# Splitting the down tiles and x slices ahead of the up quads in the step before a change of x

## The chip, the cores and the metric

One NeuronCore of a Trainium2 chip runs the whole program. The metric is device time in microseconds of one execution. The kernel before took 1399.39 us, the median of 3 runs (1398.55 to 1400.17).

## The reference, cut to what matters

Three networks run in a row: an attention over 2 x 768 tokens, a gated feed-forward layer, and a mixture of 8 experts with a Sinkhorn-normalised gate.

```python
attn_out = _attn_ref(q, k, v, n_global, n_local)       # 2 x 8 heads x 768 x 64
x = attn_out.transpose(0, 2, 1, 3).reshape(1536, 512)

h = x @ w_in                                           # 1536 x 512 @ 512 x 2048
x = (h * (1.0 / (1.0 + np.exp(-h)))) @ w_out           # @ 2048 x 512

P = mixture weights of exp(x @ w_gate)                 # 1536 x 8, 8 Sinkhorn rounds
for e in range(8):
    h = np.maximum(x @ w1[e], 0.0)                     # 512 x 1024
    out += P[:, e:e + 1] * (h @ w2[e])                 # 1024 x 512
```

## The kernel before, in words

After the attention the work is a list of 20 **steps** (`blocks`). A step is one block of the hidden layer (1024 hidden features) for one half `c` of the tokens (768 of them). Steps 0 and 1 are the two halves of the feed-forward layer's hidden features for the first tokens, steps 2 and 3 the same for the second tokens, steps 4 to 11 are the eight experts for the first tokens, and steps 12 to 19 the eight experts for the second. So x changes at the start of steps 0, 2, 4 and 12 (`turns`), and the three steps ahead of a change, other than the first, are steps 1, 3 and 11.

**The up phase of a step.** The 512 x 1024 up product is cut into 4 **quads** (2 x 2 blocks of weights and of x each), and each quad is computed with seven products P1 to P7 in place of eight (a Strassen-like form), which wants seven combinations of the four weight blocks and seven of x. Each product is done three times with operands split into a high and a low part (`up_h`, `up_l`, `xc_h`, `xc_l`), so TensorE issues 42 matmuls for a quad (`multiply`, L662).

**The down phase of a step.** Eight **down tiles** (numbered 0 to 7 here; 128 hidden features x 512) are multiplied with the hidden values into six or eight PSUM banks (`down`, L724 for steps 0 to 3, L727 for the experts). A tile takes 24 matmuls of 384 columns in steps 0 to 3, and 18 of 512 columns in expert steps. In the last tile, products P1 and P5 of the next step's first quad are put in. TensorE waits for each tile with `pe.wait_ge(down_ready, tile + 1)`.

**Where the operands come from.** SyncE (SP) issues all weight loads on one queue, in a written order. The raw buffers are two deep for either kind: the up quads (`up_raw`, 512 KB each) and the down tiles (`down_raw`, 256 KB each). `next_up(quad)` waits until the quad that is two earlier is fully split; `next_down(tile)` waits until the tile that is two earlier is split. GpSimd (POOL) adds up three further combinations of each loaded quad (`sum_up`, L471, L472, L474, L476). ScalarE (ACT) then casts raw to high (`split_up` L898, `split_down` L908, `split_x` L918), and VectorE (DVE) subtracts to get the low part (L1241 for a quad's three pieces, L1246 for a down tile, L1264 for a slice of x). A quad's first piece needs only the load, its second and third wait for POOL's four adds. The split buffers are three deep for quads and four for down tiles.

**What sets the order around the change.** Each engine works through its own list. In the down phase the lists of ACT and DVE are `down_work(s)`. In a step ahead of a change of x, DVE makes four differences of x (`combine_x`, L1257), then both engines split slices 0 to 6 of x, the next step's quads 0, 1 and 2 (called Q0, Q1 and Q2 below, Q3 being its last), and the down tiles 4 to 7 of the present step. In the kernel before this stretch is:

```python
                    for j in range(DOWN_BUFS, FT):
                        if turn is not None:
                            for slot in ((2, 3), (4, 5), (6,), ())[j - DOWN_BUFS]:
                                split_x(turn, slot)
                        split_down(s * FT + j)
                        if j < DOWN_BUFS + 2:
                            for piece in range(len(PIECES)):
                                split_up((s + 1) * FP + 1 + j - DOWN_BUFS, piece)
```

That is: slices 2 and 3, tile 4, Q1, slices 4 and 5, tile 5, Q2, slice 6, tile 6, tile 7. SP's list at the same place is Q2, tile 6, Q3, tile 7, the following step's Q0 and then the next step's first tiles.

Of the kernel before, what the change touches and what calls it, by code (L numbers as in the profile page):

```python
# [22 lines left out]
DOWN_BUFS = 4  # L23
# [6 lines left out]
def mixture_kernel(nc, qT, kT, v, n_global, n_local, w_up, w_down, w_gate, out):  # L30
# [11 lines left out]
    FT = FB // P  # L42
# [11 lines left out]
    with ExitStack() as whole:  # L54
# [205 lines left out]
        turns = [s for s in range(STEPS) if s == 0 or blocks[s][0] != blocks[s - 1][0]]  # L260
# [27 lines left out]
        def acc(c, t):  # L288
            return x_sb[:, 2 * (t // 3):2 * (t // 3) + 2, c * S + t % 3 * (DM // 2):c * S + (t % 3 + 1) * (DM // 2)]
# [10 lines left out]
        def x_slot(c, slot):  # L300
            return x_quarter(c, *X_RAW_SLOT[slot]) if slot in X_RAW_SLOT else x_sum(X_SUM_OF[slot])

        with nc.Block() as block:
            @block.sync
            def _(sp):
# [18 lines left out]
                def load_up(quad):  # L324
                    blk, i = blocks[quad // FP][1], quad % FP
                    sp.dma_start(up_raw[:, quad % RAWS, 0:4, :, :].rearrange("p s k f -> p (s k f)"),
                                 w_up[blk, i]).then_inc(up_in[quad % RAWS], 16)

                def load_down(tile):
                    blk, f = blocks[tile // FT][1], down_order[tile % FT]  # L330
                    sp.dma_start(down_raw[:, tile % RAWS, :],
                                 w_down[blk, f * P:(f + 1) * P, :]).then_inc(down_in[tile % RAWS], 16)
# [42 lines left out]
                def next_up(quad):  # L375
                    if quad < QUADS:
                        sp.wait_ge(up_ready, len(PIECES) * (quad - RAWS + 1))
                        load_up(quad)

                def next_down(tile):  # L380
                    if tile < STEPS * FT:
                        sp.wait_ge(down_ready, tile - RAWS + 1)
                        load_down(tile)

                for s in range(STEPS):
                    c, blk = blocks[s]
                    quad, tile = s * FP, s * FT
                    if s == 0:
                        next_up(quad + 2)
                    next_down(tile + 2)  # L390
                    next_down(tile + 3)
                    if s == 0:
                        next_up(quad + 3)
                    next_down(tile + 4)
                    next_down(tile + 5)
                    if s == 0:
                        next_up(quad + 4)
                    next_up(quad + 5)
                    for j in range(3):
                        next_up(quad + 6 + j)  # L400
                        next_down(tile + 6 + j)
                    next_down(tile + 9)
                    if blk == NBLK - 1:
                        for t in range(QB):
                            sp.wait_ge(acc_ready, outs_before[s] + t + 1)
                            sp.dma_start(out[(c * QB + t) * P:(c * QB + t + 1) * P, :].rearrange("p (k d) -> p k d", k=2),
                                         acc(c, t)).then_inc(stored, 16)
# [417 lines left out]
            def _(act):  # L825
# [63 lines left out]
                def split_up(quad, piece):  # L889
                    if quad >= QUADS:  # L890
                        return
                    lo, hi = PIECES[piece]
                    act.wait_ge(up_in[quad % RAWS], 16 * (quad // RAWS) + 16)
                    if quad >= UP_BUFS:
                        act.wait_ge(product, made[quad - UP_BUFS, "P4"])
                    if piece:
                        act.wait_ge(up_summed, 4 * quad + 4)
                    nc.scalar.copy(up_h[quad % UP_BUFS][:, lo:hi, :, :], up_raw[:, quad % RAWS, lo:hi, :, :]).then_inc(up_h_ready, 1)  # L898

                def split_down(tile):  # L900
                    act.wait_ge(down_in[tile % RAWS], 16 * (tile // RAWS) + 16)
                    if tile >= DOWN_BUFS:
                        before_s, before_j = divmod(tile - DOWN_BUFS, FT)
                        if before_j == FT - 1:
                            act.wait_ge(down_done, outs_before[before_s + 1])
                        else:
                            act.wait_ge(down_used, before_s * (FT - 1) + before_j + 1)
                    nc.scalar.copy(down_h[:, tile % DOWN_BUFS, :], down_raw[:, tile % RAWS, :]).then_inc(down_h_ready, 1)  # L908
# [70 lines left out]
                def hidden22(s, i):  # L979
                    act.wait_ge(summed, 2 * (s * FP + i) + 2)  # L980
                    hidden(s, i, 2, parts[:, C22, :], parts[:, C22, :], i + FP, 1)

                def hidden21(s, i):
                    act.wait_ge(product, made[s * FP + i, "P4"])
                    hidden(s, i, 3, d_ps[:, 0:HALF], parts[:, V21, :], i + FP, 0)
# [47 lines left out]
                def down_work(s):  # L1033
                    hidden22(s, FP - 1)
                    split_up((s + 1) * FP, 0)
                    hidden21(s, FP - 1)
                    turn = turns.index(s + 1) if s + 1 in turns else None
                    if turn is not None:
                        split_x(turn, 0)
                    split_up((s + 1) * FP, 1)  # L1040
                    if turn is not None:
                        split_x(turn, 1)
                    split_up((s + 1) * FP, 2)
                    for j in range(DOWN_BUFS, FT):
                        if turn is not None:
                            for slot in ((2, 3), (4, 5), (6,), ())[j - DOWN_BUFS]:
                                split_x(turn, slot)
                        split_down(s * FT + j)
                        if j < DOWN_BUFS + 2:
                            for piece in range(len(PIECES)):  # L1050
                                split_up((s + 1) * FP + 1 + j - DOWN_BUFS, piece)
# [42 lines left out]
            def _(dve):  # L1094
# [149 lines left out]
                def split_down(tile):  # L1244
                    dve.wait_ge(down_h_ready, tile + 1)
                    nc.vector.tensor_tensor(down_l[:, tile % DOWN_BUFS, :], down_raw[:, tile % RAWS, :],  # L1246
                                            down_h[:, tile % DOWN_BUFS, :].bitcast(F32), ALU.subtract).then_inc(down_ready, 1)
# [13 lines left out]
                def split_x(n, slot):  # L1261
                    c = blocks[turns[n]][0]
                    dve.wait_ge(xc_h_ready, SLOTS * n + slot + 1)
                    nc.vector.tensor_tensor(xc_l[slot][:], x_slot(c, slot), xc_h[slot][:].bitcast(F32),  # L1264
                                            ALU.subtract).then_inc(xc_ready, 1)
# [30 lines left out]
                def hidden22(s, i):  # L1296
                    hidden(s, i, 2, parts[:, C22, :], parts[:, C22, :], i + FP, 1)

                def hidden21(s, i):
                    hidden(s, i, 3, d_ps[:, 0:HALF], parts[:, V21, :], i + FP, 0)  # L1300
# [82 lines left out]
                def down_work(s):  # L1383
                    gate = s == GATE
                    hidden22(s, FP - 1)
                    if gate:
                        round_on(2)
                    hidden21(s, FP - 1)
                    turn = turns.index(s + 1) if s + 1 in turns else None
                    if turn is not None:  # L1390
                        combine_x(turn)
                        split_x(turn, 0)
                    for piece in range(len(PIECES)):
                        split_up((s + 1) * FP, piece)
                    if turn is not None:
                        split_x(turn, 1)
                    for j in range(DOWN_BUFS, FT):
                        if turn is not None:
                            for slot in ((2, 3), (4, 5), (6,), ())[j - DOWN_BUFS]:
                                split_x(turn, slot)  # L1400
                        split_down(s * FT + j)
                        if gate:
                            round_on(j - 1)
                        if j < DOWN_BUFS + 2:
                            for piece in range(len(PIECES)):
                                split_up((s + 1) * FP + 1 + j - DOWN_BUFS, piece)
                    if gate:
                        round_on(7)
# [105 lines left out]
```

## Time and profile before

| | |
|---|---|
| median of 3 runs | 1399.39 us |
| profiled execution | 1400.93 us, of which the span from first to last instruction is 1399.2 us |
| TensorE busy | 1366.5 us, 98% of the span |
| VectorE / ScalarE / GpSimd busy | 57% / 45% / 22% |
| granted TensorE clock, mean | 0.996 |

The span is the time between the first and the last instruction of the profiled execution, and the execution's own time has 1.7 us more around it. Busy shares say how much of the span an engine had an instruction running. TensorE's matmuls overlap (the next begins before the last has drained), so what one costs in a row of them is the distance from start to start, which is shorter than its duration.

### The profile page before, as it was taken

The numbers are of one execution on the slowest core, as the hardware profiler recorded it, in microseconds if no ns is written. First come the engines' busy times: TensorE is split into PE (matmuls) and PEld (weight loads), VectorE is DVE, ScalarE is ACT, GpSimd is POOL, SyncE is SP. The second block draws the span as 40 slices with busy tenths as digits, with TensorE's granted clock in tenths as the row PEclk, the third lists the DMA queues.
The fourth block names the chain that finished last, engine by engine and source line by source line (L and its number), as shares of the span: only waits on it lengthen the run. The fifth ranks groups of instructions, "written<-read, shape, count | busy, mean of one in ns | idle before, by whom it ended". The sixth has DMA issues, their size and how long they took to land.

```text
span 1399.2 us, 19778 instructions
## 1 busy us (share of the span) xinstructions
PE 1366.5 (98%) x7281; PEld 1243.9 (89%) x7281; DVE 799.9 (57%) x1459; ACT 622.7 (45%) x1320; POOL 311.2 (22%) x372
## 2 busy tenths in 40 slices
PE   7999999999999999999999999999999999999998
PEld 6878899999987989899898989899898989989897
DVE  6575748656768546464554646564554646454462
ACT  6675525434453426253443527253442525344350
POOL 5222313130404030221303020321303022130300
PEclk9999999999999999999999999999999999999999
DMA  8301322121212121222212121422212122121211
GB/s 218 98 21 31 91 61 61 61 91 46 76 34 88 46 76 48 89 76 61 91 36 86 46 83 46 128 76 61 90 45 76 45 84 83 57 90 35 76 31 60
DMA packets 64594, 97.88 MB, mean 70 GB/s; under 512 B 18416, under 2 KB 33776, under 8 KB 64496
## 3 DMA queue, kind: packets, MB, share of 16 engines
q1 hardware_dynamic: 63968, 96.31, 22.8%
q8 instruction: 61, 1.00, 0.3%
q10 hardware_dynamic: 528, 0.26, 0.1%
q14 instruction: 37, 0.30, 0.1%
HBM read 93.41 MB, written 3.15 MB: 69 GB/s over the span
## 4 chain that ended last, share of the span: by engine, by line
PE 85%; DVE 8%; ACT 2%; POOL 2%; issue 1%; DMA 1%; SPq 0%; ACTq 0%; DVEq 0%
PE bank L662 38%; PE bank L727 35%; PE bank L724 6%; PE bank L574 2%; DVE up_l L1241 2%; PE bank L538 2%; PE bank L551 1%; POOL up_raw L471 1%; DVE hid_l L1288 1%; DMA up_raw<-w_up 1%; DVE hid_h L1286 1%; ACT parts L969 1%; DVE parts L1257 1%; DVE xc_l L1264 1%; DVE down_l L1246 1%
## 5 line engine op out<-in xcount | busy, mean ns | idle before, releaser
L662 PE MATMUL bank<-xc_h,up_h 128*128 128x384 f32 x1120 | 378.0, 337 | 5.8 <-ACT bank L958 2.3
L662 PE MATMUL bank<-xc_l,up_h 128*128 128x384 f32 x1120 | 376.4, 336 | 0.0
L662 PE MATMUL bank<-xc_h,up_l 128*128 128x384 f32 x1120 | 376.3, 336 | 0.0
L727 PE MATMUL bank<-down_h,hid_h 128*128 128x512 f32 x768 | 300.2, 391 | 1.9 <-DVE down_l L1246 1.9
L727 PE MATMUL bank<-down_l,hid_h 128*128 128x512 f32 x768 | 300.3, 391 | 0.0
L727 PE MATMUL bank<-down_h,hid_l 128*128 128x512 f32 x768 | 300.3, 391 | 0.0
L471 POOL TENSOR_TENSOR up_raw<-up_raw 128x256 f32<-128x256 f32 x80 | 78.0, 975 | 916.8 <-DMA up_raw<-w_up 916.8
L1241 DVE TENSOR_TENSOR up_l<-up_raw,up_h 128x512 fp32r<-128x512 f32 (+1 forms) x240 | 205.1, 887 | 67.9 <-ACT up_h L898 67.8
L662 PEld LDWEIGHTS bank<-xc_h,up_h 128*128 128x128 f32 x1120 | 211.2, 189 | 12.5 <-issue 6.5
L662 PEld LDWEIGHTS bank<-xc_l,up_h 128*128 128x128 f32 x1120 | 211.2, 189 | 3.1 <-issue 0.2
L662 PEld LDWEIGHTS bank<-xc_h,up_l 128*128 128x128 f32 x1120 | 211.4, 189 | 0.0
L898 ACT CAST up_h<-up_raw 128x512 fp32r<-128x512 f32 (+1 forms) x240 | 157.6, 687 | 87.1 <-POOL up_raw L476 75.2
L727 PEld LDWEIGHTS bank<-down_h,hid_l 128*128 128x128 f32 x768 | 144.5, 188 | 30.4
L727 PEld LDWEIGHTS bank<-down_h,hid_h 128*128 128x128 f32 x768 | 144.5, 188 | 30.2 <-DVE down_l L1246 2.3
L727 PEld LDWEIGHTS bank<-down_l,hid_h 128*128 128x128 f32 x768 | 144.5, 188 | 28.1
L929 ACT COPY bank<-bank 128x384 f32<-128x384 f32 x80 | 37.1, 463 | 283.6 <-PE bank L662 283.6
L1427 DVE SCALAR_TENSOR_TENSOR x_sb<-bank,mix,x_sb 128x512 f32<-128x512 f32 x84 | 60.0, 751 | 178.8 <-PE bank L727 178.8
L1283 DVE SCALAR_TENSOR_TENSOR hid_l<-bank,hid_h 128x384 fp32r<-128x384 f32 x128 | 71.3, 557 | 114.7 <-ACT hid_h L963 114.7
L1246 DVE TENSOR_TENSOR down_l<-down_raw,down_h 128x512 fp32r<-128x512 f32 x160 | 119.3, 754 | 27.6 <-ACT down_h L908 27.5
L908 ACT CAST down_h<-down_raw 128x512 fp32r<-128x512 f32 x160 | 98.4, 618 | 73.9 <-PE bank L727 62.9
L1283 DVE SCALAR_TENSOR_TENSOR hid_l<-parts,hid_h 128x384 fp32r<-128x384 f32 x128 | 75.7, 592 | 71.2 <-ACT hid_h L963 69.1
L963 ACT ACTIVATE hid_h<-parts 128x384 fp32r<-128x384 f32 x128 | 67.1, 524 | 98.2 <-DVE parts L1271 78.3
(116 smaller groups left out, 1501.4 us busy)
## 6 DMA issues: line engine op xcount, KB each, us to landing
up_raw<-w_up SPq DMA_DIRECT2D x80, 512.0 KB, 3.7
down_raw<-w_down SPq DMA_DIRECT2D x160, 256.0 KB, 2.7
q_sb<-qT SPq DMA_DIRECT2D x12, 256.0 KB, 4.0
v_sb<-v SPq DMA_DIRECT2D x24, 128.0 KB, 4.1
out<-x_sb SPq DMA_DIRECT2D x12, 256.0 KB, 2.6
k_sb<-kT SPq DMA_DIRECT2D x11, 256.0 KB, 4.3
k_sb<-kT ACTq DMA_DIRECT2D x1, 256.0 KB, 3.9
vg_sb<-v SPq DMA_DIRECT2D x16, 4.0 KB, 2.3
```

The costliest lines, as they stand in the source:

```text
L471: nc.gpsimd.tensor_tensor(w[4], w[3], w[2], ALU.add).then_inc(up_summed, 1)
L662: mm = nc.tensor.matmul(ps[:, 0:HALF], a[quad % UP_BUFS][:, w, k, :], b[x][:, k, :], start=(n == 0 and not add), stop=(n == 5), skip_group ...
L724: mm = nc.tensor.matmul(ps[:, 0:HALF], w[a][:, t // 2 * P:t // 2 * P + P], x[b][:, t % 2, :], start=start, stop=stop)
L727: mm = nc.tensor.matmul(ps[:], x[a][:, t // 3, t % 3 * P:t % 3 * P + P], w[b], start=start, stop=stop)
L898: nc.scalar.copy(up_h[quad % UP_BUFS][:, lo:hi, :, :], up_raw[:, quad % RAWS, lo:hi, :, :]).then_inc(up_h_ready, 1)
L908: nc.scalar.copy(down_h[:, tile % DOWN_BUFS, :], down_raw[:, tile % RAWS, :]).then_inc(down_h_ready, 1)
L929: nc.scalar.copy(b_ps[i % 2][:, 0:HALF], a_ps[i % 2][:, 0:HALF]).then_inc(kept, 1)
L963: nc.scalar.activation(hid_h[:, f, half, :], src, ACT.Relu).then_inc(hid_h_ready, 1)
L1241: nc.vector.tensor_tensor(up_l[quad % UP_BUFS][:, lo:hi, :, :], up_raw[:, quad % RAWS, lo:hi, :, :], up_h[quad % UP_BUFS][:, lo:hi, :, :]. ...
L1246: nc.vector.tensor_tensor(down_l[:, tile % DOWN_BUFS, :], down_raw[:, tile % RAWS, :], down_h[:, tile % DOWN_BUFS, :].bitcast(F32), ALU.su ...
L1283: nc.vector.scalar_tensor_tensor(low, src, 0.0, h.bitcast(F32), ALU.max, ALU.subtract).then_inc(hid_ready, 1)
L1427: nc.vector.scalar_tensor_tensor(acc(c, t), part, weight, acc(c, t), ALU.mult, ALU.add).then_inc(acc_ready, 1)
```

## The change

In the steps ahead of a change of x (1, 3 and 11), ACT and DVE split slices 2 and 3, tile 4, slices 4 and 5, tile 5, then Q1, then slice 6 and tile 6, then Q2, then tile 7. SP issues tile 6 ahead of Q2, tile 7 ahead of Q3, and the next step's tile 0 ahead of the following step's Q0. All other steps are as they were, and no instruction is added or removed. The hunk of `down_work` is the same on ACT and DVE but for the gate's rounds, which stay in place.

```diff
@@ SP @@
                     for j in range(3):
+                        if s + 1 in turns:
+                            next_down(tile + 6 + j)
                         next_up(quad + 6 + j)
-                        next_down(tile + 6 + j)
+                        if s + 1 not in turns:
+                            next_down(tile + 6 + j)
                     next_down(tile + 9)
@@ down_work of ACT and of DVE @@
                     for j in range(DOWN_BUFS, FT):
-                        if turn is not None:
-                            for slot in ((2, 3), (4, 5), (6,), ())[j - DOWN_BUFS]:
+                        if turn is not None and j == DOWN_BUFS:
+                            for slot in (2, 3):
                                 split_x(turn, slot)
-                        split_down(s * FT + j)
+                            split_down(s * FT + j)
+                            for slot in (4, 5):
+                                split_x(turn, slot)
+                            split_down(s * FT + j + 1)
+                        elif turn is not None and j == DOWN_BUFS + 1:
+                            split_x(turn, 6)
+                            split_down(s * FT + j + 1)
+                        elif turn is None or j == FT - 1:
+                            split_down(s * FT + j)
                         if j < DOWN_BUFS + 2:
                             for piece in range(len(PIECES)):
                                 split_up((s + 1) * FP + 1 + j - DOWN_BUFS, piece)
```

DVE's list in the down phase of step 1, before, from the split of slice 3 on. `xc_l` rows are slices of x, `down_l` rows are down tiles (4, then 5, then 6 and 7), `up_l0` is Q1 and `up_l1` is Q2:

```order
L1264 TENSOR_TENSOR xc_l3_70<-x_sb_49,xc_h3_65 128x768
L1246 TENSOR_TENSOR down_l_81<-down_raw_52,down_h_80 128x512
L1241 TENSOR_TENSOR up_l0_73<-up_raw_51,up_h0_72 128x768
L1241 TENSOR_TENSOR up_l0_73<-up_raw_51,up_h0_72 128x512 x2
L1264 TENSOR_TENSOR xc_l4_71<-x_sb_49,xc_h4_66 128x768
L1264 TENSOR_TENSOR xc_l5_76<-parts_50,xc_h5_74 128x768
L1246 TENSOR_TENSOR down_l_81<-down_raw_52,down_h_80 128x512
L1241 TENSOR_TENSOR up_l1_83<-up_raw_51,up_h1_82 128x768
L1241 TENSOR_TENSOR up_l1_83<-up_raw_51,up_h1_82 128x512 x2
L1264 TENSOR_TENSOR xc_l6_77<-parts_50,xc_h6_75 128x768
L1246 TENSOR_TENSOR down_l_81<-down_raw_52,down_h_80 128x512 x2
```

The same place in the changed kernel (its line numbers are 11 higher here):

```order
L1275 TENSOR_TENSOR xc_l3_70<-x_sb_49,xc_h3_65 128x768
L1257 TENSOR_TENSOR down_l_81<-down_raw_52,down_h_80 128x512
L1275 TENSOR_TENSOR xc_l4_71<-x_sb_49,xc_h4_66 128x768
L1275 TENSOR_TENSOR xc_l5_76<-parts_50,xc_h5_74 128x768
L1257 TENSOR_TENSOR down_l_81<-down_raw_52,down_h_80 128x512
L1252 TENSOR_TENSOR up_l0_73<-up_raw_51,up_h0_72 128x768
L1252 TENSOR_TENSOR up_l0_73<-up_raw_51,up_h0_72 128x512 x2
L1275 TENSOR_TENSOR xc_l6_77<-parts_50,xc_h6_75 128x768
L1257 TENSOR_TENSOR down_l_81<-down_raw_52,down_h_80 128x512
L1252 TENSOR_TENSOR up_l1_83<-up_raw_51,up_h1_82 128x768
L1252 TENSOR_TENSOR up_l1_83<-up_raw_51,up_h1_82 128x512 x2
L1257 TENSOR_TENSOR down_l_81<-down_raw_52,down_h_80 128x512
```

Tile 5 now stands ahead of Q1, and slice 6 with tile 6 ahead of Q2; tile 7 alone stays behind Q2. ScalarE's list moves in the same way.

SP's list at the end of step 1, before, from the loads of Q1 and Q2 (first row) to the six down loads that begin with the next step's tile 0:

```order
L326 DMA up_raw_51<-w_up 128x1024 x2
L331 DMA down_raw_52<-w_down 128x512
L326 DMA up_raw_51<-w_up 128x1024
L331 DMA down_raw_52<-w_down 128x512
L326 DMA up_raw_51<-w_up 128x1024
L331 DMA down_raw_52<-w_down 128x512 x6
```

In the changed kernel:

```order
L326 DMA up_raw_51<-w_up 128x1024
L331 DMA down_raw_52<-w_down 128x512
L326 DMA up_raw_51<-w_up 128x1024
L331 DMA down_raw_52<-w_down 128x512
L326 DMA up_raw_51<-w_up 128x1024
L331 DMA down_raw_52<-w_down 128x512
L326 DMA up_raw_51<-w_up 128x1024
L331 DMA down_raw_52<-w_down 128x512 x5
```

Before, the order is Q1, Q2, tile 6, Q3, tile 7, the following Q0, the next step's tile 0 and on. Now it is Q1, tile 6, Q2, tile 7, Q3, tile 0, the following Q0, tile 1 and on: each of the three up loads has gone behind the down load that stood behind it.

## Rows read from the trace of the kernel before

**Rows 1.** The page, busy time, share of the span and instructions of each engine.

```profile
PE 1366.5 (98%) x7281; PEld 1243.9 (89%) x7281; DVE 799.9 (57%) x1459; ACT 622.7 (45%) x1320; POOL 311.2 (22%) x372
```

**Rows 2.** Groups of instructions: line, engine, tiles, count | busy, mean ns | idle before, releaser.

```profile
L727 PE MATMUL bank<-down_h,hid_h 128*128 128x512 f32 x768 | 300.2, 391 | 1.9 <-DVE down_l L1246 1.9
L724 PE MATMUL bank<-hid_h,down_h 128*128 128x384 f32 x256 | 86.2, 337 | 5.3 <-DVE down_l L1246 3.2 <-DVE hid_l L1288 2.1
```

**Rows 3.** Timeline of TensorE at tile 6, steps 1, 3 and 11: start, duration, what, [idle before].

```profile
247.97 0.34 PE L724 MATMUL bank<-hid_h,down_l 128*128 128x384 f32 x1
249.88 0.44 PE L724 MATMUL bank<-hid_h,down_h 128*128 128x384 f32 x1 [1.57 <-DVE down_l L1246]
250.16 0.34 PE L724 MATMUL bank<-hid_l,down_h 128*128 128x384 f32 x1
...
379.10 0.44 PE L724 MATMUL bank<-hid_h,down_h 128*128 128x384 f32 x1 [1.58 <-DVE down_l L1246]
...
886.95 0.39 PE L727 MATMUL bank<-down_h,hid_l 128*128 128x512 f32 x1
889.21 0.50 PE L727 MATMUL bank<-down_h,hid_h 128*128 128x512 f32 x1 [1.87 <-DVE down_l L1246]
```

**Rows 4.** The chain that ended last, down phases of steps 10, 11, 12: start, us, what.

```profile
799.74 2.08 PE bank L727 x9
...
861.71 2.08 PE bank L727 x9
...
927.49 2.08 PE bank L727 x9
```

**Rows 5.** Busy time by stretch for TensorE: busy (count), granted clock, DMA share, GB/s.

```profile
891.00:894.00 3.00, 3.00 (x8) 0.50 0.34 126
448.60:452.00 3.40, 3.34 (x16) 1.00 0.41 114
```

**Rows 6.** The chain that ended last, down phase of step 1, then tiles of step 2.

```profile
230.36 0.87 DVE xc_l L1264
231.22 2.08 DVE up_l L1241 x3
...
233.33 3.64 DMA up_raw<-w_up
...
237.04 5.35 POOL up_raw L471
...
243.97 0.75 POOL up_raw L476
...
245.48 2.33 DVE up_l L1241 x2
247.81 1.41 DVE xc_l L1264
...
292.39 28.89 PE bank L724 x165
```

**Rows 7.** Timeline of VectorE, step 1: tile 4, and the first piece of Q2.

```profile
235.82 0.68 DVE L1246 TENSOR_TENSOR down_l<-down_raw,down_h 128x512 fp32r<-128x512 f32 x1
...
240.84 0.95 DVE L1241 TENSOR_TENSOR up_l<-up_raw,up_h 128x768 fp32r<-128x768 f32 x1
```

**Rows 8.** Timeline of ScalarE, step 1: the first piece of Q2.

```profile
236.99 0.84 ACT L898 CAST up_h<-up_raw 128x768 fp32r<-128x768 f32 x1 [2.16 <-DMA up_raw<-w_up]
```

**Rows 9.** Timeline of the SP queue, step 1, and the page's DMA issues of down tiles.

```profile
236.53 0.33 SPq L331 DMA_DIRECT2D down_raw<-w_down  x1
...
down_raw<-w_down SPq DMA_DIRECT2D x160, 256.0 KB, 2.7
```

**Rows 10.** The chain that ended last, step 11.

```profile
872.67 4.91 DMA up_raw<-w_up
...
877.65 4.07 POOL up_raw L471
```

**Rows 11.** Timeline of TensorE in the gate's step 4, before a matmul of the gate.

```profile
448.66 0.46 PE L769 MATMUL bank<-mix,ones 128*128 128x96 f32 x2 [2.22 <-DVE mix L1324]
```

More of the change, by code:

```diff
@@ L1397, in down_work @@
                     for j in range(DOWN_BUFS, FT):
-                        if turn is not None:
-                            for slot in ((2, 3), (4, 5), (6,), ())[j - DOWN_BUFS]:
+                        if turn is not None and j == DOWN_BUFS:
+                            for slot in (2, 3):
                                 split_x(turn, slot)
-                        split_down(s * FT + j)
+                            split_down(s * FT + j)
+                            for slot in (4, 5):
+                                split_x(turn, slot)
+                            split_down(s * FT + j + 1)
+                        elif turn is not None and j == DOWN_BUFS + 1:
+                            split_x(turn, 6)
+                            split_down(s * FT + j + 1)
+                        elif turn is None or j == FT - 1:
+                            split_down(s * FT + j)
                         if gate:
```

## The prediction, made before the changed kernel ran

> **What bounds the kernel now.** I read the busy times first: TensorE is busy 1366.5 us of a span of 1399.2 us [rows 1]. A change that adds or removes no matmul can only win TensorE's idle time, or time that it spends at a lower clock. Next I read TensorE's groups for what ended its idle time. The two groups that begin a down tile show 3.2 and 1.9 us ended by VectorE's `down_l`, the split of a down tile [rows 2]. The timeline finds all of it in three places: 1.57 us at 249.88, 1.58 us at 379.10 and 1.87 us at 889.21 [rows 3]. These are steps 1, 3 and 11, each before the first matmul of down tile 6.
>
> The chain of waits says why tile 6 is late [rows 6]. VectorE ends the split of Q0 at 233.30, SP then issues Q2's load (233.33), POOL begins its adds at 237.04, and the first takes 5.35 us. The fourth ends at 244.72. Only then are Q2's second and third pieces split (245.48, 2.33 us), then slice 6 of x (247.81, 1.41 us), and only then tile 6, which stood behind them in the lists of ScalarE and VectorE. Tile 6 does not need Q2. The wait is one of order.
>
> **The price of the wait.** In step 1 the matmul before the wait begins at 247.97 and the one after it at 249.88 [rows 3]. In a full row, starts lie 28.89 / 165 = 0.175 us apart [rows 6], so 1.74 us are lost, and the next start (0.28 in place of 0.175) loses 0.11 more: 1.85 us. Step 3 has the same wait: 1.85 us. For step 11 I compare whole steps: the same point of the down phase comes at 799.74, 861.71 and 927.49 [rows 4], so a regular step lasts 61.97 us and this one 65.78 us, 3.81 us more. Of these, 886.95 to 889.21 less one regular distance (2.08 / 9 = 0.23) gives 2.03 us, with the restart 2.14 us. The other 1.67 us are a slow spell right behind the wait: from 891 to 894 the granted clock is 0.50, so the 1.2 GHz level, with 8 matmuls where 13 would fit [rows 5].
>
> **The change part by part.**
>
> *Tile 6 ahead of Q2, slices 4 and 5 and tile 5 ahead of Q1.* From the split of tile 4 at 235.82 (done about 236.45) [rows 7], VectorE's new list is two slices of 0.87, tile 5 of 0.68, Q1 of 2.08, slice 6 of 0.87 and tile 6 of 0.68 [rows 6, 7]: 6.05 us, so tile 6 is ready at 242.5. TensorE, not having waited, wants it at 247.97 + 0.175 = 248.14. It is 5.6 us early. Its load is issued at 236.53 as before, and lands 2.7 us later [rows 9], at 239.2, in time for ScalarE, which waits ahead of VectorE here (it idled 2.16 us before its cast at 236.99 [rows 8]). Step 11 runs 639.34 us behind step 1 (872.67 against 233.33 for Q2's load [rows 6, 10]): tile 6 is ready at 881.8, wanted at 887.18. All three waits go: **1.85 + 1.85 + 2.14 = 5.84 us**, and with them the cause of the slow spell, **1.67 us**. Sum: **7.51 us**.
>
> *Tile 5 ahead of Q1 and the same number of x slices.* Nothing is won (no wait stands at tile 5). Q1 is split by 240.9 in place of 238.5, and the next step wants it only after tile 7 and its own first quad, over 10 us later. Cost nothing.
>
> *Down loads ahead of up loads.* Q2's load now waits for tile 4's split and stands behind tile 6's load: it is issued at about 237.1 in place of 233.33. It lands after 3.64 us at the least, 240.7. At the most I allow the 4.91 us of step 11 [rows 10], in which tile 6's load was under way beside it (issued at 236.53 + 639.34 = 875.87, while Q2's ran from 872.67 to 877.6): 242.0. Q3 and the following Q0 also come a few us later, with a whole up phase to hide them.
>
> *What is late next: tile 7, which stays behind Q2.* POOL's first add took 5.35 us where its fourth took 0.75. It ended at 242.39, 0.6 us after VectorE's last instruction in a row ended (240.84 + 0.95 = 241.79) [rows 6, 7], so it seems held off while VectorE runs without a pause. Now VectorE runs without a pause until the first piece of Q2 is done, 242.5 + 0.95 = 243.4. The first add then ends at 244.0, the other three 2.33 us later, at 246.3. From the fourth add to the end of the split of tile 7 I take the 3.09 us to the end of Q2's pieces in the chain (244.72 to 247.81) plus 0.68: tile 7 is ready at 250.1. TensorE wants it 24 x 0.175 = 4.2 us after tile 6, at 252.3: 2.2 us to spare. In step 11 it is ready at 889.4 and wanted at 887.18 + 18 x 0.23 = 891.3: 1.9 us to spare. Cost nothing, as the likely value. The other end: landing at 242.0 and then the full 7.68 us that four adds took after landing before (237.04 to 244.72) give 249.7, and tile 7 at 253.5, a wait of 1.2 us. A gain beyond the old wait is excluded: TensorE cannot run earlier than without one. I take the first value, since the long add is tied to VectorE's row of work in both steps where it is seen (5.35 and 4.07 us [rows 6, 10]), and with the later landing that row is over.
>
> The Trainium skill (SBUF — State Buffer, section Who interferes with whom) says that a VectorE instruction with two SBUF inputs and a GpSimd instruction that reads SBUF shut each other out for a whole instruction, whichever starts first. The trace shows the shutting out, but for some five VectorE instructions on end rather than one. By that rule the adds would get in between VectorE's instructions; tile 6 would come up to 4 x 0.75 us later, at 245.5, still in time, tile 7 earlier, and the sum would stay 7.51 us with the next rival less likely.
>
> **How that stands to the median.** The sum is made on the profiled execution, 1400.93 us, 1.54 us above the median: it gives 1393.4. Taken from the median of 1399.39, 7.51 gives 1391.9. But 1.54 is about the price of one slow spell, and if the median run has none at step 11, only 5.84 comes off: 1393.55. A wait is not always followed by such a spell: behind the 2.22 us in step 4 the clock stayed 1.00 [rows 5, 11]. I take **1393.0**. [...]
>
> **The rivals.**
>
> 1. *The wait moves to tile 7.* For it: tile 7 stays behind Q2, and Q2 is loaded 3.8 us later. Against it: 2 us to spare. At half of the bad end it costs 0.6 us in each step, 1399.39 - 5.84 + 1.8 = 1395.4; at all of it 1.2 us, 1397.2.
> 2. *The gate hides part.* Step 4 has stretches in which TensorE waits for VectorE's rounds (2.22 us at 448.66 [rows 11]). If these rounds did not start earlier with the rest, the gains of steps 1 and 3 would be lost and 1399.39 - 2.14 = 1397.3 remain. Against it: the gate's chain starts from TensorE's own logits.
> 3. *Slower: the four adds are all held off.* If each took 5.35 us, they would end at 240.7 + 21.4 = 262.1 and tile 7 be ready at 265.9, 13.6 us late, 11.7 us worse than the old wait, three times: 1434. It decides from the point where the four adds need over 252.3 + 1.85 - 3.8 - 240.7 = 9.7 us after landing (7.68 before). Against it: behind Q2's first piece VectorE has nothing it could do.
> 4. *No effect.* Tile 6 is late for another reason than order, its load or buffer: 1399.4. Against it: in the chain Q2's pieces, slice 6 and tile 6 follow each other without a gap (245.48, 247.81, and TensorE at 249.88) [rows 3, 6].
>
> **How the numbers follow.** Forecast 0.73, rival 1 0.11, rival 2 0.05, rival 3 0.03, rival 4 0.08. A difference under 0.2% (2.8 us) is about what a measurement of this kernel cannot tell from none. Forecast and rival 1 are faster by more than that: 0.84. Rivals 2 and 4 are within it: 0.13. Slower: 0.03. The range begins at 1391.0, the 1391.9 with the 0.8 us by which runs differ from their median, and ends at 1396.8, most of the way to rival 1's bad end.
>
> **What would show it.** In the changed profile no TensorE idle time in steps 1, 3 and 11 is ended by `down_l`; step 11 lasts 62 us like step 10; tile 6 is split 5 us before TensorE wants it; POOL's four adds for Q2 end near 246.3 and 885.6. The prediction is wrong if a wait appears before tile 7, if POOL's adds end later than 248.5 in step 1, or if a slow spell follows with no wait before it.

## The result, and the profile after

The changed kernel takes 1393.23 us, the median of 7 runs (1391.3 to 1394.97), against 1398.55 us of the kernel before in the same rounds (7 runs, 1397.01 to 1400.17): 5.3 us less, ratio 0.996, 95% interval [0.995, 0.997]. The profiled execution took 1393.23 us, with a span of 1391.4 us. The time is inside the range on record and 0.2 us from the 1393.0 forecast. The kernel before stands 0.8 us lower in these rounds than the 1399.39 that the forecast started from, so the gain to compare with the sum is 5.3 us.

The page of the changed kernel, busy time by engine, where [rows 1] stood before, and its groups of matmuls that begin a down tile (idle time before them after the second bar), as [rows 2]:

```profile
PE 1363.1 (98%) x7281; PEld 1241.3 (89%) x7281; DVE 805.2 (58%) x1459; ACT 621.7 (45%) x1320; POOL 303.1 (22%) x372
```

```profile
L730 PE MATMUL bank<-down_h,hid_h 128*128 128x512 f32 x768 | 299.9, 391 | 0.0
L727 PE MATMUL bank<-hid_h,down_h 128*128 128x384 f32 x256 | 86.0, 336 | 2.4 <-DVE hid_l L1299 2.4
```

No idle time of TensorE is ended by `down_l` any more: 3.2 and 1.9 us have gone. What stays is the wait for `hid_l`, 2.4 us where it was 2.1, which the change does not touch. The same points of the down phase as in [rows 4], in the chain that ended last:

```profile
795.78 2.08 PE bank L730 x9
...
857.75 2.08 PE bank L730 x9
...
919.72 2.08 PE bank L730 x9
```

Step 11 lasts 919.72 - 857.75 = 61.97 us, just as step 10 does. It was 65.78. VectorE's list in step 1, the counterpart of [rows 7], from tile 4 on:

```profile
234.38 0.68 DVE L1257 TENSOR_TENSOR down_l<-down_raw,down_h 128x512 fp32r<-128x512 f32 x1
...
237.32 2.15 DVE L1252 TENSOR_TENSOR up_l<-up_raw,up_h 128x768 fp32r<-128x768 f32 x3
239.39 0.95 DVE L1275 TENSOR_TENSOR xc_l<-parts,xc_h 128x768 fp32r<-128x768 f32 x1
240.26 0.69 DVE L1257 TENSOR_TENSOR down_l<-down_raw,down_h 128x512 fp32r<-128x512 f32 x1
240.86 0.95 DVE L1252 TENSOR_TENSOR up_l<-up_raw,up_h 128x768 fp32r<-128x768 f32 x1
245.49 2.31 DVE L1252 TENSOR_TENSOR up_l<-up_raw,up_h 128x512 fp32r<-128x512 f32 x2 [3.68 <-ACT up_h L901]
247.73 1.22 DVE L1257 TENSOR_TENSOR down_l<-down_raw,down_h 128x512 fp32r<-128x512 f32 x1
```

Tile 4 begins 1.44 us earlier than before (234.38 against 235.82). The trace of before has two slow spells ahead of step 0 (granted clock 0.50 from 126.2 to 129.5 and from 143.3 to 146.6), that of after has none there (1.00 from 100 to 150). All that follows is to be read with that shift. Tile 6 is split at 240.26 + 0.69 = 240.95, with the shift undone 242.4; 242.5 was forecast. Tile 7 follows at 247.73 and takes 1.22 us; TensorE starts on it at 250.85. POOL's adds of Q2 and the first of Q3, as the rows of POOL in [rows 6]:

```profile
239.21 3.20 POOL L474 TENSOR_TENSOR up_raw<-up_raw 128x256 f32<-128x256 f32 x1 [15.30 <-DMA up_raw<-w_up]
242.36 0.73 POOL L475 TENSOR_TENSOR up_raw<-up_raw 128x256 f32<-128x256 f32 x1
...
243.99 0.74 POOL L479 TENSOR_TENSOR up_raw<-up_raw 128x256 f32<-128x256 f32 x1
244.69 0.73 POOL L474 TENSOR_TENSOR up_raw<-up_raw 128x256 f32<-128x256 f32 x1
```

The first add now starts later (239.21 in place of 237.04), since Q2's load comes later, and yet ends at the same distance from VectorE's row: 242.41, that is 0.6 us after VectorE's last instruction in a row (240.86 + 0.95 = 241.81). The fourth ends at 244.73, with the shift undone 246.2, where 246.3 was forecast. In step 3 Q2's load lands when VectorE's row is already over, and the first add takes 0.74 us.

### The profile page after: what moved, and what is told of

Its sections match the earlier page's. It is cut to its first block, busy times and chain, and to the rows that moved or that the text cites. A ratio compares the mean times of both kernels' runs of the same rounds, so it can differ in the third digit from the quotient of the medians.

```text
span 1391.4 us, 19778 instructions
## 1 busy us (share of the span) xinstructions
PE 1363.1 (98%) x7281; PEld 1241.3 (89%) x7281; DVE 805.2 (58%) x1459; ACT 621.7 (45%) x1320; POOL 303.1 (22%) x372
## 4 chain that ended last, share of the span: by engine, by line
PE 89%; DVE 7%; ACT 2%; issue 1%; DMA 0%; SPq 0%; DVEq 0%; ACTq 0%
PE bank L730 37%; PE bank L665 37%; PE bank L727 9%; PE bank L577 2%; DVE hid_l L1299 2%; PE bank L541 2%; DVE up_l L1252 1%; PE bank L554 1%; DVE hid_h L1297 1%; ACT parts L972 1%; DVE parts L1282 1%; DVE down_l L1257 0%; DVE parts L1287 0%; PE bank L588 0%; ACT prob L833 0%
## 5 line engine op out<-in xcount | busy, mean ns | idle before, releaser
L474 POOL TENSOR_TENSOR up_raw<-up_raw 128x256 f32<-128x256 f32 x80 | 68.3, 854 | 916.4 <-DMA up_raw<-w_up 916.4
L1257 DVE TENSOR_TENSOR down_l<-down_raw,down_h 128x512 fp32r<-128x512 f32 x160 | 123.7, 779 | 27.7 <-ACT down_h L911 27.5
```

Of the source, the lines that this page charges most:

```text
L474: nc.gpsimd.tensor_tensor(w[4], w[3], w[2], ALU.add).then_inc(up_summed, 1)
```

## The experiments

E1 to E4, E5 to E8 and E9 with E10 are three sets, each with its own runs of the kernel before beside it. The edits are against the changed kernel unless they say otherwise.

**E1: the lists alone.** SP's loads are put back in the order of before.

```diff
                     for j in range(3):
-                        if s + 1 in turns:
-                            next_down(tile + 6 + j)
                         next_up(quad + 6 + j)
-                        if s + 1 not in turns:
-                            next_down(tile + 6 + j)
+                        next_down(tile + 6 + j)
```

> ScalarE's and VectorE's new lists alone, with SP's loads in the order of before. Theory (tile 6 was late only because it stood behind Q2's split in the two lists): no wait of TensorE for down_l in steps 1, 3 and 11, tile 6 split about 5.5 us before it is wanted, step 11 lasts 62 us, 5 to 7.5 us faster than before, as the whole change. Rival (the loads' order carries part of it, since tile 6's load was behind Q2's in the queue): a wait of up to 1.9 us per step stays or moves to tile 7, 0 to 3 us faster.

1393.46 us against 1399.09, ratio 0.9953 [0.994, 0.9967]. No idle time ended by `down_l`:

```profile
L727 PE MATMUL bank<-down_h,hid_h 128*128 128x512 f32 x768 | 299.4, 390 | 0.0
L724 PE MATMUL bank<-hid_h,down_h 128*128 128x384 f32 x256 | 86.0, 336 | 2.3 <-DVE hid_l L1296 2.3
```

POOL's first add of Q2 in step 1, and VectorE's last instructions of the row that it falls into:

```profile
236.90 6.87 POOL L471 TENSOR_TENSOR up_raw<-up_raw 128x256 f32<-128x256 f32 x1 [11.63 <-DMA up_raw<-w_up]
```

```profile
241.62 0.68 DVE L1254 TENSOR_TENSOR down_l<-down_raw,down_h 128x512 fp32r<-128x512 f32 x1
242.22 0.95 DVE L1249 TENSOR_TENSOR up_l<-up_raw,up_h 128x768 fp32r<-128x768 f32 x1
```

The new lists carry the whole gain (5.6 us here). And the add, whose data is there at 236.90 as in the kernel before, now takes 6.87 us: it ends at 243.77, 0.6 us after VectorE's row ends (242.22 + 0.95 = 243.17), which is longer here because slice 6 and tile 6 stand in it.

**E2: the loads alone.** SP's new order, with `down_work` of before on both engines (against the kernel before, this is the first hunk of the diff alone).

```diff
                     for j in range(3):
+                        if s + 1 in turns:
+                            next_down(tile + 6 + j)
                         next_up(quad + 6 + j)
-                        next_down(tile + 6 + j)
+                        if s + 1 not in turns:
+                            next_down(tile + 6 + j)
```

> SP's new order of loads alone, with the lists of before. Theory: Q2's load is issued 3.8 us later, but POOL's first add ends when VectorE's row of work ends either way, so TensorE waits for tile 6 as before (1.57, 1.58 and 1.87 us) and the time is that of before, within 1.5 us. Rival (the load carries part of it): the waits shrink or, with Q2 later, grow by up to 3.8 us each, up to 11 us slower.

1402.02 us against 1399.09, ratio 1.002 [1.0011, 1.0029]: 2.9 us slower. My expectation of no change was wrong. TensorE's waits at tile 6 in steps 1 and 3 grew from 1.57 and 1.58 us:

```profile
248.31 0.44 PE L727 MATMUL bank<-hid_h,down_h 128*128 128x384 f32 x1 [2.01 <-DVE down_l L1249]
...
379.98 0.69 PE L727 MATMUL bank<-hid_h,down_h 128*128 128x384 f32 x1 [2.51 <-DVE down_l L1249]
```

```profile
243.42 2.29 DVE L1244 TENSOR_TENSOR up_l<-up_raw,up_h 128x512 fp32r<-128x512 f32 x2 [2.98 <-ACT up_h L901]
245.63 1.49 DVE L1267 TENSOR_TENSOR xc_l<-parts,xc_h 128x768 fp32r<-128x768 f32 x1
247.05 1.81 DVE L1249 TENSOR_TENSOR down_l<-down_raw,down_h 128x512 fp32r<-128x512 f32 x2
```

```profile
246.38 1.32 POOL L479 TENSOR_TENSOR up_raw<-up_raw 128x256 f32<-128x256 f32 x1
```

In step 1 Q2's pieces are no later than before: tile 4 begins 1.98 us earlier in this run (233.84), and so do they (243.42 against 245.48, 2.06). But the two tiles behind them take 1.81 us in place of 1.28 in step 1, because POOL, whose adds of Q3 now come later (the last runs from 246.38 for 1.32 us), takes turns with VectorE while tile 6 is split. In step 3 Q2's pieces are late:

```profile
371.17 0.74 POOL L474 TENSOR_TENSOR up_raw<-up_raw 128x256 f32<-128x256 f32 x1 [17.08 <-DMA up_raw<-w_up]
```

```profile
375.59 2.34 DVE L1244 TENSOR_TENSOR up_l<-up_raw,up_h 128x512 fp32r<-128x512 f32 x2 [2.17 <-ACT up_h L901]
```

VectorE's row had ended at 370.08, so nothing held the add; it waited for the load, and the pieces begin 0.9 us later than the 374.70 of before, while TensorE comes to tile 6 at the same 377.5. There the rival was right: the load sets the time. Step 11's wait is 1.7 us, not longer.

The waits grew by 0.44 and 0.93 us and shrank by 0.2 us in step 11, 1.2 us together. This trace also has three slow spells where that of before has none (granted clock 0.50 from 249.9 to 253.2, from 379.6 to 382.9 and from 451.3 to 454.6), the first 1.6 us after the grown wait of step 1, the second beginning in that of step 3, and none at step 11's. Over all runs the mean granted clock is 0.9960 for E2 and 0.9971 for the kernel before. One spell of 1.67 us in 1399 us lowers it by about 0.0012, so by this estimate E2 has about one spell more in a run, which makes up the rest of the 2.9 us.

**E3: tile 6 alone goes ahead.** Slices 4 and 5 and tile 5 stay behind Q1, SP's order is that of before.

```diff
                         if turn is not None and j == DOWN_BUFS:
                             for slot in (2, 3):
                                 split_x(turn, slot)
                             split_down(s * FT + j)
-                            for slot in (4, 5):
-                                split_x(turn, slot)
-                            split_down(s * FT + j + 1)
                         elif turn is not None and j == DOWN_BUFS + 1:
+                            for slot in (4, 5):
+                                split_x(turn, slot)
+                            split_down(s * FT + j)
                             split_x(turn, 6)
                             split_down(s * FT + j + 1)
```

> Of the lists' changes only slice 6 and tile 6 go ahead of Q2; slices 4 and 5 and tile 5 stay behind Q1, and SP's order is that of before. Theory (one move carries the gain): no wait for down_l in the three steps, 5 to 7.5 us faster than before. Rival (the early tile 5 is needed too, because it frees the raw buffer): a wait for tile 6 or tile 7 of 0.5 us or more in each step.

1393.01 us against 1399.09, ratio 0.9945 [0.9931, 0.9958], and no idle time ended by `down_l`: 6.1 us. One move, slice 6 and tile 6 ahead of Q2, is enough for all of it.

**E4 and E8: the change in step 11 alone, and in steps 1 and 3 alone.** The new lists and the new order of loads stand under a condition.

```diff
-                        if s + 1 in turns:
+                        if s == 11:
                             next_down(tile + 6 + j)
                         next_up(quad + 6 + j)
-                        if s + 1 not in turns:
+                        if not (s == 11):
                             next_down(tile + 6 + j)
```

The two lists have the same condition, and E8 has `s in (1, 3)` for it.

> The change in step 11 alone. Theory (three waits of their own price that simply add up): the waits at steps 1 and 3 stay at 1.57 us, that of step 11 goes, and the time is 2.1 us shorter than before, 3.8 us where the run of before has the slow spell behind it. Rival (the later steps hide what the earlier ones win or lose): the time falls by all 5 us or not at all.

> The change in steps 1 and 3 alone. Theory: the waits there go, the one of step 11 stays at 1.87 us, and the time is 3.7 us shorter than before. Together with the run of step 11 alone the two gains make up that of the whole change. Rival (the gate's step 4 swallows what steps 1 and 3 win): no gain over before.

E4: 1397.31 us against 1399.09, ratio 0.9985 [0.9976, 0.9994], 1.8 us. E8: 1395.01 us against 1399.33, ratio 0.9972 [0.996, 0.9983], 4.3 us. By the intervals that is 0.8 to 3.4 us and 2.4 to 5.6 us. Together 6.1 us, where the whole change won 5.3 us in its own rounds and 6.8 in E10's. What steps 1 and 3 win comes through the gate's step 4. E8 also keeps the old wait of step 11, and shows its price without a slow spell:

```profile
883.40 0.50 PE L730 MATMUL bank<-down_h,hid_h 128*128 128x512 f32 x1 [1.87 <-DVE down_l L1262]
```

```profile
855.90 2.08 PE bank L730 x9
...
920.08 2.08 PE bank L730 x9
```

The wait is the same 1.87 us as in [rows 3], but the step lasts 64.18 us, 2.21 more than a regular one, where the kernel before had 3.81. So 2.21 us is the wait, and the other 1.6 us came with a spell that the same wait does not always bring. E4 says the same of the median: it won 1.8 us, at most 3.4, and not the 3.81 us that wait and spell cost together.

**E5: Q2's load three tiles late.** It shows where the slack of tile 7 ends.

```diff
+                    if s + 1 in turns:
+                        for j in range(3):
+                            next_down(tile + 6 + j)
                     for j in range(3):
-                        if s + 1 in turns:
-                            next_down(tile + 6 + j)
                         next_up(quad + 6 + j)
```

> The changed kernel with Q2's load behind three down loads (tiles 6, 7 and the next step's tile 0), so that it waits for tile 6's split: issued at about 241.4 in step 1 in place of 235.5. Theory (tile 7 waits for Q2 in the lists and has about 1.9 us to spare): Q2 lands about 245.1, four adds need 3.1 us with VectorE idle, tile 7 is ready 3.7 us after them at 251.9 where it is wanted at 250.9, so a wait of about 1 us (0.5 to 2) before tile 7 in each of the three steps, and 3 us slower than the changed kernel. Rival (the loads' order has slack of more than 6 us): no wait before tile 7, time of the changed kernel.

1402.27 us against 1399.33, ratio 1.0023 [1.0013, 1.0033], 2.9 us slower than before where the changed kernel is 5.3 faster: 8 us behind it (9 us behind E7, which ran in the same set), where 3 were expected. The waits are there, before tile 7, and larger:

```profile
252.87 0.44 PE L728 MATMUL bank<-hid_h,down_h 128*128 128x384 f32 x1 [2.20 <-DVE down_l L1258]
...
384.48 0.44 PE L728 MATMUL bank<-hid_h,down_h 128*128 128x384 f32 x1 [2.38 <-DVE down_l L1258]
...
895.83 0.71 PE L731 MATMUL bank<-down_h,hid_h 128*128 128x512 f32 x1 [3.32 <-DVE down_l L1258]
```

```profile
244.95 0.74 POOL L475 TENSOR_TENSOR up_raw<-up_raw 128x256 f32<-128x256 f32 x1 [22.63 <-DMA up_raw<-w_up]
245.65 0.74 POOL L476 TENSOR_TENSOR up_raw<-up_raw 128x256 f32<-128x256 f32 x1
246.46 1.33 POOL L478 TENSOR_TENSOR up_raw<-up_raw 128x256 f32<-128x256 f32 x1
247.87 0.74 POOL L480 TENSOR_TENSOR up_raw<-up_raw 128x256 f32<-128x256 f32 x1
```

```profile
249.37 2.31 DVE L1253 TENSOR_TENSOR up_l<-up_raw,up_h 128x512 fp32r<-128x512 f32 x2 [2.17 <-ACT up_h L902]
251.60 1.21 DVE L1258 TENSOR_TENSOR down_l<-down_raw,down_h 128x512 fp32r<-128x512 f32 x1
```

With no row of VectorE running, the first add takes 0.74 us. The four need 3.66 us, as the third shares its time with Q2's first piece, and from the fourth add's end (248.61) to the end of tile 7 (252.81) it is 4.2 us and not the 3.7 that I took: VectorE's last pieces and tile 7 run beside POOL's adds of Q3 and take about twice as long. Both terms together put tile 7 at 252.8 in place of 251.9. The waits sum to 7.9 us, and in step 1 (252 to 260) and step 11 the clock was also below full. So the loads' order is free only within limits: three down loads ahead of Q2 are too many.

**E6: a wait added.** The kernel before, with one more wait on VectorE.

```diff
                         if turn is not None:
+                            if j == DOWN_BUFS + 1:
+                                dve.wait_ge(up_summed, 4 * ((s + 1) * FP + 2) + 1)
                             for slot in ((2, 3), (4, 5), (6,), ())[j - DOWN_BUFS]:
                                 split_x(turn, slot)
```

> The kernel before, with one wait added on VectorE: ahead of slice 4 it waits until POOL's first add of Q2 is done. Theory (POOL's add is held off as long as VectorE's row of instructions has no gap, and is let in by any gap): the first add takes 0.7 to 2.3 us in place of 5.35, the pause costs VectorE under 1 us, and POOL's adds, once running, take turns with VectorE, so Q2's adds end 1 to 2 us earlier than 244.7 and TensorE's waits of 1.6 to 1.9 us shrink by as much or go. Rival A (the second add is held off again when VectorE goes on): the adds end no earlier and the waits stay or grow by up to 1 us. Rival B (the first add is slow of itself, whatever VectorE does): it still takes about 5 us and the waits grow by 3 us each.

1395.79 us against 1399.33, ratio 0.9975 [0.9965, 0.9985]: 3.5 us faster, by nothing but a wait.

```profile
237.12 2.03 POOL L471 TENSOR_TENSOR up_raw<-up_raw 128x256 f32<-128x256 f32 x1 [11.80 <-DMA up_raw<-w_up]
239.12 0.73 POOL L472 TENSOR_TENSOR up_raw<-up_raw 128x256 f32<-128x256 f32 x1
239.92 1.33 POOL L474 TENSOR_TENSOR up_raw<-up_raw 128x256 f32<-128x256 f32 x1
241.34 1.34 POOL L476 TENSOR_TENSOR up_raw<-up_raw 128x256 f32<-128x256 f32 x1
```

```profile
236.40 2.16 DVE L1241 TENSOR_TENSOR up_l<-up_raw,up_h 128x768 fp32r<-128x768 f32 x3
239.19 1.48 DVE L1264 TENSOR_TENSOR xc_l<-x_sb,xc_h 128x768 fp32r<-128x768 f32 x1 [0.63 <-POOL up_raw L471]
240.58 1.49 DVE L1264 TENSOR_TENSOR xc_l<-parts,xc_h 128x768 fp32r<-128x768 f32 x1
```

```profile
248.99 0.44 PE L724 MATMUL bank<-hid_h,down_h 128*128 128x384 f32 x1 [0.74 <-DVE down_l L1246]
...
888.15 0.50 PE L727 MATMUL bank<-down_h,hid_h 128*128 128x512 f32 x1 [1.03 <-DVE down_l L1246]
```

VectorE pauses for 0.63 us, and the add that took 5.35 us ends after 2.03, at 239.15, again 0.6 us after VectorE's last instruction (236.40 + 2.16 = 238.56). From there the two engines take turns, one instruction each: VectorE's slices take 1.48 in place of 0.95 and POOL's adds 1.33 in place of 0.74. Q2's adds end at 242.68, 2.0 us earlier than before, and TensorE's three waits shrink to 0.74, 0.74 and 1.03 us. They shrink by 0.8 us only, as VectorE itself comes later to Q2 (243.14) and needs 3.78 us for its three pieces beside POOL's adds. So the first add's 5.35 us were no property of the add. Both rivals fall. The waits give 2.5 of the 3.5 us; the mean granted clock of these runs is also higher (0.9984 against 0.9974), by the estimate under E2 somewhat less than one spell fewer in a run, which fits the rest but is not shown apart.

**E7: tile 7 goes ahead of Q2 as well.**

```diff
                         elif turn is not None and j == DOWN_BUFS + 1:
                             split_x(turn, 6)
                             split_down(s * FT + j + 1)
-                        elif turn is None or j == FT - 1:
+                            split_down(s * FT + j + 2)
+                        elif turn is None:
                             split_down(s * FT + j)
```

> The changed kernel with tile 7 ahead of Q2 as well. Theory: tile 7 is ready at about 242.1 in place of 248.9 in step 1, far from any wait; as no wait stood there, the time is that of the changed kernel within 0.1%. Rival (something behind Q2 becomes late, since VectorE's row and so POOL's hold-off are 0.6 us longer): up to 2 us slower.

1393.24 us against 1399.33, ratio 0.9959 [0.9945, 0.9972]: the time of the changed kernel, as no wait stood there. The tile has over 7 us more to spare, and nothing is won by it. The trace says something more on the hold-off of POOL's add in step 1:

```profile
238.74 2.79 POOL L474 TENSOR_TENSOR up_raw<-up_raw 128x256 f32<-128x256 f32 x1 [16.70 <-DMA up_raw<-w_up]
```

```profile
239.64 1.28 DVE L1258 TENSOR_TENSOR down_l<-down_raw,down_h 128x512 fp32r<-128x512 f32 x2
240.85 1.50 DVE L1253 TENSOR_TENSOR up_l<-up_raw,up_h 128x768 fp32r<-128x768 f32 x1
```

```profile
239.97 0.83 ACT L901 CAST up_h<-up_raw 128x768 fp32r<-128x768 f32 x1
```

The add ends at 241.53, again 0.6 us after tiles 6 and 7 (239.64 + 1.28 = 240.92). But here VectorE shows no idle time behind them: Q2's first piece starts at 240.85, takes 1.50 in place of 0.95 us, and the add got in ahead of it. What sets this piece apart is that ScalarE's cast, which it needs, ended only at 240.80, just before. So the row that holds POOL off seems to be one of instructions whose inputs are there already; this rests on step 1 and on the same picture in step 11 (2.19 us), and no run was made for it.

**E9 and E10: the same idea in the gate's step, and the changed kernel beside it.** The hunk stands in both lists, ScalarE's and VectorE's. In step 4, [rows 11] showed TensorE waiting 2.22 us for VectorE's rounds. VectorE splits Q1 and Q2 between these rounds, which nobody wants yet.

```diff
-                        if j < DOWN_BUFS + 2:
+                        places = (DOWN_BUFS + 1, FT - 1) if s == GATE else (DOWN_BUFS, DOWN_BUFS + 1)
+                        if j in places:
                             for piece in range(len(PIECES)):
-                                split_up((s + 1) * FP + 1 + j - DOWN_BUFS, piece)
+                                split_up((s + 1) * FP + 1 + places.index(j), piece)
```

> The changed kernel, and the same idea in the gate's step 4: there Q1 is split after tile 5 and Q2 after tile 7 and its gate round, in place of after tiles 4 and 5. Theory (in step 4 VectorE's rounds wait behind splits that nobody wants yet, Q2's taking about 3 us): the waits of 0.56 and 2.05 us before the gate's matmuls go, 2.6 us faster than the changed kernel. Rival (the next step's tile 0 is loaded only after Q2 is split, and then is late, or slices of the work come to stand on the next step's path): a new wait at the start of step 5, 0 to 3 us slower than the changed kernel.

> The changed kernel once more, on the chip and in the rounds of the gate variant, to compare with it: 5 to 6 us faster than before, no wait of TensorE for down_l. Step 11 lasts 62.0 us whether or not a slow spell stands elsewhere in the run.

E9: 1389.96 us (1388.63 to 1390.77) against 1400.12, ratio 0.9928 [0.9914, 0.9942]. E10: 1393.3 us (1391.31 to 1394.67), ratio 0.9952 [0.9938, 0.9965]. The gate variant beats the changed kernel by 3.3 us (their runs do not overlap) and the kernel before by 10.2. TensorE's group of the gate's matmuls, first of E10, then of E9:

```profile
L772 PE MATMUL bank<-mix,ones 128*128 128x96 f32 x16 | 3.2, 279 | 3.0 <-DVE mix L1335 2.9
```

```profile
L772 PE MATMUL bank<-mix,ones 128*128 128x96 f32 x16 | 3.1, 272 | 0.9 <-DVE mix L1336 0.8
```

Their idle time falls from 3.0 to 0.9 us, 2.1 of the 2.6 expected; one wait of 0.82 us is left, and no new one came up at the start of step 5. Another 0.5 us is idle time that `hid_l` ended (2.3 us in E10, 1.8 in E9); the last 0.7 us of the 3.3 stay open.

## Why the prediction was right

*The wait was one of order.* Right. The chain ran through Q2 to tile 6 only by the lists. E3 moves just that and has the whole gain; E1 has it without the loads.

*The price of the three waits, 5.84 us.* Right in kind and size, as far as runs can tell: 1.8 us (E4) and 4.3 us (E8) were won apart, 2.1 and 3.7 forecast, and for the wait of step 11 E8 gives 2.21 us where I had 2.14. The changed kernel beside before gives 5.3 and 6.8 us (E10), the lists alone 5.6.

*The slow spell, 1.67 us.* It was in the profiled execution of before and is gone in that of after. As a term of the median it mostly does not count: the same 1.87 us wait brought none in E8, and E4 won at most 3.4 us by its interval. The gain measured, 5.3 us (4.2 to 7.0 by the interval), is nearer to 5.84 than to 7.51. The mechanism was right; that 1393.0 came out to 0.2 us is luck. It stood between two readings that lie 1.65 us apart, the kernel before had moved by 0.8 us, and runs of the changed kernel differ by 3.7 us. The profile of after has a spell elsewhere, in the gate's step 4 behind a wait of 2.05 us, where before had none behind 2.22 [rows 5, 11]. Its timeline of TensorE, and its granted clock (the figure after the count) in the stretch around:

```profile
443.07 0.46 PE L772 MATMUL bank<-mix,ones 128*128 128x96 f32 x2 [2.05 <-DVE mix L1335]
```

```profile
440.00:450.00 10.00, 7.95 (x30) 0.83 0.35 105
```

So the three waits were not the only ones that a spell can follow.

*Tile 6 ready 5.6 us early.* It came at 240.95, 242.4 without the shift, and TensorE started on it at 246.69, 5.7 us later.

*Tile 7 with 2.2 us to spare.* Right in sign, 0.3 us too good. Ready at 247.73 + 1.22 = 248.95, in the time of before 250.4, where 250.1 was forecast, with 252.3 wanted: 1.9 us to spare (1.5 in step 11, where 1.9 was forecast). The term that was mis-sized is the split of the tile itself, for which I took the 0.68 us of a tile with POOL idle; beside POOL's adds of Q3 it takes 1.22. In E5 that term and a second like it made the waits 2.2 to 3.3 us, where I expected about 1. Rival 1 was a real danger: with Q2's load 6 us later it came true.

*POOL held off while VectorE runs without a pause.* Right for a row whose inputs are there, and now shown: 5.35, 3.20 and 6.87 us for the same add in step 1, each ending 0.6 us after VectorE's row, and 2.03 us with a pause (E6). E7 narrows it: there the add got in with no pause to be seen, ahead of an instruction whose input had only just come. The Trainium skill (SBUF — State Buffer, Who interferes with whom) says of two such instructions that the pair of ports they share is locked by one of them at a time. The trace agrees in this, and once the first add is in, the engines do take turns; but as I read the page, a blocked instruction would wait for one instruction of the other engine, and the add that comes upon a running row waited for up to nine. For these the measurement decides.

*The loads' order costs nothing.* True beside the new lists (E1 gives 1393.46 us, the changed kernel 1393.23), not by itself: without the lists it costs 2.9 us (E2). *The gate hides part* (rival 2) fell with E8, *no effect* (rival 4) and *slower* (rival 3) with the result.

## What to carry to other kernels

When an engine waits at a list's end, read the chain back to the item that was not needed for it: an in-order list turns a late input of one item into a wait of all behind it, and the cure is to put first what is wanted first, not what was loaded first. Before moving items behind a slow one, add up when the last of them is wanted, with the durations that they have beside the neighbour that will then run, not those of a quiet stretch. And look at the same idea at the other places that the profile names: in the gate's step it was worth another 3.3 us.

## What the runs showed of the hardware

- An add of POOL that starts while VectorE runs two-input instructions in a row, their inputs there already, was held until that row ended: it took 3.20, 5.35 and 6.87 us in step 1 of three kernels, always ending 0.6 us after VectorE's last instruction, and 0.74 us where VectorE was idle (E5). In E7 an add got in after 2.79 us between two instructions of VectorE with no idle time between them, the second having got its input only then (240.80 for a start at 240.85).
- After the first add is let in, the engines take turns by single instructions: POOL's adds take 1.33 us in place of 0.74, VectorE's slices 1.48 in place of 0.95 (E6). One added pause of 0.63 us on VectorE in each of three steps made the kernel 3.5 us faster.
- The same wait of TensorE, 1.87 us, was followed by 3 us at the 1.2 GHz level in one execution (granted clock 0.50 [rows 5]) and by none in another (E8). Nor does a longer wait decide it: the clock fell at waits of 2.01 and 2.51 us (E2) and of 2.20 us (E5), but not at one of 2.38 us in the same trace of E5, nor behind 2.22 us in that of before [rows 5, 11].
- Runs of the changed kernel lie up to 3.7 us apart (1391.3 to 1394.97).
